# First pair in a new order, two buffers for the up products' results, and other orders of copies and sums in steps 1 and 2

## The edit

For the first pair alone: w_phi comes from the host already as a block-diagonal 128 x 256 array and is split by one ScalarE copy and one VectorE subtraction; k is split ahead of it on VectorE, while q is split by ScalarE and GpSimd. The maximum and subtraction of k go head by head, with a semaphore each; q is projected into a PSUM region of its own, with no wait for k's subtraction, and the warm-up matmuls behind it are 6 instead of 10. A warm-up of 11 matmuls on a zeroed slice stands ahead of everything instead of 7 on the identity. `h_up` gets two buffers, used by turns, so its sums wait for `activate` of step q - 2. In steps 1 and 2 ScalarE's taps, VectorE's sums and `activate`, `g_low`, `w_sums` and `w_low`, and TensorE's transpose of the last pair, stand in other orders. Some attention buffers change their place in SBUF.

```diff
-WARM_UP = 10
+FIRST_WARM_UP = 11
+WARM_UP = 6
...
-        h_up = sb("h_up", [P, 2, block_cols])
+        h_up = sb("h_up", [P, 2, 2, block_cols])
...
+        qT_ps = qn_ps[:, 0:2 * BANK]
+        num_ps = qn_ps[:, 2 * BANK:4 * BANK].rearrange("p (h n) -> p h n", h=2)
+        first_q_ps = qn_ps[:, 4 * BANK - s_tiles * 2 * feat:4 * BANK]
...
-            nc.gpsimd.memset(w_bd_hi[:, :].bitcast(F32), 0.0).then_inc(w_bd_zero, 1)
-            nc.gpsimd.memset(w_bd_lo[:, :].bitcast(F32), 0.0).then_inc(w_bd_zero, 1)
+            nc.gpsimd.memset(k_phi[:, 0, 0, 0, :], 0.0).then_inc(warm_zero, 1)
...
+                if used(2 * p):
+                    pool.wait_ge(qk_hi_ok, 2 * p + w)
+                else:
+                    pool.wait_ge(first_q_hi, 1)
                 nc.gpsimd.tensor_tensor(qk_lo[:, w, 0:seq], qk_raw[:, w, :], qk_hi[:, w, 0:seq].bitcast(F32),
                                         ALU.subtract).then_inc(qk_lo_ok, 1)
...
+            split_lo(0, 1)
...
-            for h in range(2):
-                act.dma_start(w_twice[h * head_dim:(h + 1) * head_dim, :], w_phi[:, :]).then_inc(const_in, 16)
+            act.dma_start(w_bd[:, :], w_phi[:, :]).then_inc(const_in, 16)
...
-                    if h == 0:
+                    if h == 0 and not used(2 * p):
+                        act.wait_ge(first_u_ok, 1)
+                    elif h == 0 or not used(2 * p):
                         act.wait_ge(u_ok, 2 * p + 1)
...
-                if q > 0:
-                    act.wait_ge(g_ok, q)
-                nc.scalar.activation(h_up[:, 1, 0:HALF], up_ps[:, 0, 0:HALF], ACT.Copy).then_inc(tap_ok, 1)
+                if q > 1:
+                    act.wait_ge(g_ok, q - 1)
+                nc.scalar.activation(h_up[:, q % 2, 1, 0:HALF], up_ps[:, 0, 0:HALF], ACT.Copy).then_inc(tap_ok, 1)
...
+            act.wait_ge(warm_zero, 1)
+            nc.scalar.activation(u[0:1, 0, 0:1], k_phi[0:1, 0, 0, 0, 0:1], ACT.Exp)
+            act.wait_ge(const_in, 16)
+            nc.scalar.activation(w_bd_hi[:, :], w_bd[:, :], ACT.Copy).then_inc(w_bd_hi_ok, 1)
+            act.wait_ge(q_in, 16)
+            nc.scalar.activation(qk_hi[:, 1, 0:seq], qk_raw[:, 1, :], ACT.Copy).then_inc(first_q_hi, 1)
             k_features(0)
...
             tap(1, 0)
             tap(1, 1)
+            tap(1, 2)
             g_split(0)
+            keep_c21(1)
             keep_xT(last_pair)
             w_split(3, 0)
-            tap(1, 2)
-            keep_c21(1)
...
+                if q == 2:
+                    tap(q, 1)
                 if st.fresh(q - 1):
                     d_split(q - 1)
                 if change:
                     xo_split(x + 1, B21)
-                if real:
+                if real and q > 2:
...
-            def split_first(w):
-
-                dve.wait_ge((k_in, q_in)[w], 16)
-                nc.vector.tensor_copy(qk_hi[:, w, 0:seq], qk_raw[:, w, :]).then_inc(qk_hi_ok, 1)
-                dve.wait_ge(qk_hi_ok, w + 1)
-                nc.vector.tensor_tensor(qk_lo[:, w, 0:seq], qk_raw[:, w, :],
-                                        qk_hi[:, w, 0:seq].bitcast(F32), ALU.subtract).then_inc(qk_lo_ok, 1)
+            def split_first():
+
+                dve.wait_ge(k_in, 16)
+                nc.vector.tensor_copy(qk_hi[:, 0, 0:seq], qk_raw[:, 0, :]).then_inc(qk_hi_ok, 1)
+                dve.wait_ge(qk_hi_ok, 1)
+                nc.vector.tensor_tensor(qk_lo[:, 0, 0:seq], qk_raw[:, 0, :],
+                                        qk_hi[:, 0, 0:seq].bitcast(F32), ALU.subtract).then_inc(first_k_lo, 1)
+
+            def subtract_first_max():
+
+                def heads(ap):
+                    return ap.rearrange("p (t h) f -> p t h f", h=2)
+
+                proj = heads(proj_ps[0:S_TILE, 0:s_tiles * 2 * feat].rearrange("p (a f) -> p a f", f=feat))
+                dve.wait_ge(proj_ok, 1)
+                for h in range(2):
+                    top = row_max[:, 0, h * s_tiles:(h + 1) * s_tiles]
+                    nc.vector.tensor_reduce(top, proj[:, :, h, :], AX_X, ALU.max, apply_absolute_value=True
+                                            ).then_inc((first_max_ok, max_ok)[h], 1)
+                    dve.wait_ge((first_max_ok, max_ok)[h], 1)
+                    nc.vector.tensor_tensor(heads(u[:, :, :])[:, :, h, :], proj[:, :, h, :],
+                                            top.unsqueeze(2).to_broadcast([S_TILE, s_tiles, feat]),
+                                            ALU.subtract).then_inc((first_u_ok, u_ok)[h], 1)
 
             def subtract_max(p, w):
 
                 n = 2 * p + w + 1
-                proj = proj_ps[0:S_TILE, 0:s_tiles * 2 * feat].rearrange("p (a f) -> p a f", f=feat)
+                of = proj_ps[:, 0:s_tiles * 2 * feat] if used(2 * p) else first_q_ps
+                proj = of[0:S_TILE, :].rearrange("p (a f) -> p a f", f=feat)
...
-                subtract_max(p, 0)
+                if first:
+                    subtract_first_max()
+                else:
+                    subtract_max(p, 0)
...
             def keep_c11(q):
-                if q > 0:
-                    dve.wait_ge(g_ok, q)
+                if q > 1:
+                    dve.wait_ge(g_ok, q - 1)
                 dve.wait_ge(tap_ok, TAPS * q + 1)
                 dve.wait_ge(prod_ok, PRODS * q + 2)
-                nc.vector.tensor_tensor(h_up[:, 0, 0:HALF], taps[:, 0, :], up_ps[:, 1, 0:HALF], ALU.add
+                nc.vector.tensor_tensor(h_up[:, q % 2, 0, 0:HALF], taps[:, 0, :], up_ps[:, 1, 0:HALF], ALU.add
...
-            split_first(0)
-            dve.wait_ge(const_in, 32)
-            dve.wait_ge(w_bd_zero, 2)
-            for h in range(2):
-                rows, cols = slice(h * head_dim, (h + 1) * head_dim), slice(h * feat, (h + 1) * feat)
-                nc.vector.tensor_copy(w_bd_hi[rows, cols], w_twice[rows, :]).then_inc(w_bd_hi_ok, 1)
-            for h in range(2):
-                rows, cols = slice(h * head_dim, (h + 1) * head_dim), slice(h * feat, (h + 1) * feat)
-                dve.wait_ge(w_bd_hi_ok, h + 1)
-                nc.vector.tensor_tensor(w_bd_lo[rows, cols], w_twice[rows, :],
-                                        w_bd_hi[rows, cols].bitcast(F32), ALU.subtract).then_inc(w_bd_ok, 1)
-            split_first(1)
+            split_first()
+            dve.wait_ge(w_bd_hi_ok, 1)
+            nc.vector.tensor_tensor(w_bd_lo[:, :], w_bd[:, :], w_bd_hi[:, :].bitcast(F32), ALU.subtract
+                                    ).then_inc(w_bd_ok, 1)
             pair(0, first=True)
...
+            normalise(last_pair, 1)
+            keep_c11(1)
             activate(0)
-            keep_c11(1)
-            normalise(last_pair, 1)
-            g_low(0)
             w_sums(3)
             keep_c22(1)
-            w_low(3, 0)
+            g_low(0)
             keep_c12(1)
             clip(1)
+            w_low(3, 0)
...
+                if q == 2:
+                    keep_c11(q)
                 activate(q - 1)
-                if real:
+                if real and q > 2:
                     keep_c11(q)
                 g_low(q - 1)
...
+                if q == 2:
+                    keep_c22(q)
                 if st.fresh(q + 2):
...
-                pe.wait_ge(qk_lo_ok, 2 * p + w + 1)
                 if used(2 * p + w):
+                    pe.wait_ge(qk_lo_ok, 2 * p + w)
+                else:
+                    pe.wait_ge(first_k_lo, 1)
+                if used(2 * p):
                     pe.wait_ge(u_ok, 2 * p + w)
+                of = proj_ps if used(2 * p) or w == 0 else first_q_ps
                 for t in range(s_tiles):
                     cols = slice(t * S_TILE, (t + 1) * S_TILE)
-                    last = product(proj_ps[0:S_TILE, t * 2 * feat:(t + 1) * 2 * feat],
+                    last = product(of[0:S_TILE, t * 2 * feat:(t + 1) * 2 * feat],
                                    [(qk_hi[:, w, cols], qk_lo[:, w, cols], w_bd_hi[:, :], w_bd_lo[:, :])])
...
                 project(p, 0)
-                if first:
-                    warm_up(WARM_UP)
-                else:
+                if not first:
                     transpose_q(p - 1, 1)
                     numerators(p - 1, 0)
                     numerators(p - 1, 1)
                 project(p, 1)
-                if not first:
+                if first:
+                    warm_up(WARM_UP)
+                else:
                     transpose_x(p - 1)
...
+            pe.wait_ge(warm_zero, 1)
+            for _ in range(FIRST_WARM_UP):
+                nc.tensor.matmul(qT_ps[:, 0:P], k_phi[:, 0, 0, 0, :], k_phi[:, 0, 0, 0, :], start=True, stop=True)
+            pe.wait_ge(w_bd_ok, 1)
+            pe.wait_ge(pads_ok, 6)
             pe.wait_ge(ident_ok, 2)
-            warm_up(WARM_UP - 3)
-            pe.wait_ge(w_bd_ok, 2)
-            pe.wait_ge(pads_ok, 6)
             pair(0, first=True)
...
             up_fifth(1)
+            up_seventh(1)
             transpose_x(last_pair)
```

(60 more changed lines are left out.)

## What the kernel has to compute

```python
def phi(x):                                   # q, k: 4 x 8 heads x 576 x 64
    proj = einsum('bhsd,df->bhsf', x, w_phi)  # w_phi: 64 x 128
    proj = proj - max(abs(proj), axis=-1, keepdims=True)
    return concatenate([exp(proj), exp(-proj)], axis=-1)
kv  = einsum('bhsf,bhsd->bhfd', phi(k), v)
z   = sum(phi(k), axis=2)
num = einsum('bhsf,bhfd->bhsd', phi(q), kv)
den = einsum('bhsf,bhf->bhs', phi(q), z)[..., None] + 1e-06
x   = (num / den), heads put side by side     # 2304 tokens x 512
h = x @ w_in;  g = where(h > 0, h, exp(min(h, 0)) - 1);  x = g @ w_out    # d_ff 2048
h = x @ w_in2; g = h * clip(h + 3, 0, 6) / 6;            out = g @ w_out2
```

## Baseline

| | |
|---|---|
| time, median of 3 runs | 996.5 us (996.39 to 998.09) |
| the profiled execution | 996.87 us, span 995.0 us |
| TensorE busy | 984.6 us (99%) |
| VectorE, ScalarE, GpSimd busy | 537.6, 411.0, 84.1 us |
| up products (L1034), down products (L1060) | 2016 and 2304 matmuls |

### Profiler output for the unedited kernel

One profiled execution on the slowest core, in us unless ns is written; L12 is line 12 of the kernel. 1 busy time (PEld: TensorE's weight loads), 2 busy tenths in 40 slices (PEclk: granted clock), 3 DMA queues, 4 the chain that ended last, 5 costly groups with the idle time before them and its releaser, 6 DMA issues.

```text
span 995.0 us, 15773 instructions
## 1 busy us (share of the span) xinstructions
PE 984.6 (99%) x6354; PEld 929.2 (93%) x6354; DVE 537.6 (54%) x645; ACT 411.0 (41%) x554; POOL 84.1 (8%) x68
## 2 busy tenths in 40 slices
PE   8999999999999999999999999999999999999998
PEld 8999999998899999999999999999999999999997
DVE  5666666665757644356353577666643335433332
ACT  2444445554544533324332355545443234433322
POOL 1221275550000000000000000000000000000000
PEclk9999999999999999999999999999999999999999
DMA  2322221255575766445463434765874653637311
GB/s 78 103 67 71 71 71 46 65 213 202 205 271 211 276 276 231 155 195 190 159 232 127 192 138 171 261 235 222 322 297 161 255 200 150 232 125 288 136 66 64
DMA packets 43573, 174.92 MB, mean 176 GB/s; under 512 B 21376, under 2 KB 21504, under 8 KB 31232
## 3 DMA queue, kind: packets, MB, share of 16 engines
q1 hardware_dynamic: 43360, 174.11, 46.9%
q10 hardware_dynamic: 160, 0.07, 0.0%
HBM read 123.31 MB, written 50.86 MB: 175 GB/s over the span
## 4 chain that ended last, share of the span: by engine, by line
PE 95%; DVE 2%; ACT 1%; issue 0%; DMA 0%; ACTq 0%; DVEq 0%
PE out_ps L1060 40%; PE up_ps L1034 34%; PE kv_ps L970 7%; PE num_ps L993 6%; PE proj_ps L945 6%; PE qT_ps L982 2%; PE qT_ps L1003 1%; DMA w_twice<-w_phi 0%; DVE t_up L809 0%; ACT t_up L549 0%; ACT g_hi L561 0%; DVE g_lo L817 0%; DVE t_up L826 0%; ACT xo_hi L518 0%; ACT qT_phi L490 0%
## 5 line engine op out<-in xcount | busy, mean ns | idle before, releaser
L1034 PE MATMUL up_ps<-xo_hi,w_ring 128*128 128x384 f32 x1344 | 375.2, 336 | 2.6 <-DVE h_up L833 1.1
L1060 PE MATMUL out_ps<-g_hi,d_ring 128*128 128x512 f32 (+1 forms) x1536 | 332.1, 338 | 0.0
L1060 PEld LDWEIGHTS out_ps<-g_hi,d_ring 128*128 128x128 f32 x1536 | 253.1, 188 | 26.8
L1034 PEld LDWEIGHTS up_ps<-xo_hi,w_ring 128*128 128x128 f32 x1344 | 246.2, 188 | 8.7 <-issue 4.6
L1034 PE MATMUL up_ps<-xo_lo,w_ring 128*128 128x384 f32 x672 | 225.9, 336 | 0.0
L1060 PE MATMUL out_ps<-g_lo,d_ring 128*128 128x512 f32 (+1 forms) x768 | 198.1, 339 | 0.0
L568 ACT ACTIVATE taps<-up_ps 128x384 f32<-128x384 f32 x144 | 70.6, 490 | 201.7 <-PE up_ps L1034 200.9
L1060 PEld LDWEIGHTS out_ps<-g_lo,d_ring 128*128 128x128 f32 x768 | 131.2, 188 | 17.0
L1034 PEld LDWEIGHTS up_ps<-xo_lo,w_ring 128*128 128x128 f32 x672 | 126.1, 188 | 4.5
L817 DVE TENSOR_TENSOR g_lo<-t_up,g_hi 128x1536 fp32r<-128x1536 f32 x48 | 84.4, 1758 | 45.4 <-ACT g_hi L561 45.4
L844 DVE TENSOR_TENSOR h_up<-taps,up_ps 128x384 f32<-128x384 f32 x48 | 26.6, 554 | 122.0 <-PE up_ps L1034 121.9
(11 more groups left out here) (76 smaller groups left out, 887.2 us busy)
## 6 DMA issues: line engine op xcount, KB each, us to landing
w_ring<-up_split SPq DMA_DIRECT2D x32, 1792.0 KB, 7.8
d_ring<-down_split SPq DMA_DIRECT2D x32, 1024.0 KB, 7.9
up_split<-w_ring SPq DMA_DIRECT2D x16, 1792.0 KB, 6.7
down_split<-d_ring SPq DMA_DIRECT2D x16, 1024.0 KB, 9.1
qk_raw<-qk SPq DMA_DIRECT2D x32, 288.0 KB, 4.4
w_raw<-w_up SPq DMA_DIRECT2D x16, 512.0 KB, 9.0
d_raw<-w_down SPq DMA_DIRECT2D x16, 512.0 KB, 7.0
v_ones<-v SPq DMA_DIRECT2D x32, 145.0 KB
```

The costliest lines, as they stand in the source:

```text
L1034: last = nc.tensor.matmul(up_ps[:, bank, 0:HALF], w_ring[:, q % RING, s, cols], o[:, b, k, :], start=(first and m == 0), stop=(m == 5), sk ...
L1060: last = nc.tensor.matmul(out_ps[:, at:at + piece.stop - piece.start], d_ring[:, q % RING, s, r, cols], g[:, q % 2, r, piece], start=(i == ...
```

## Measured

The edit hardly moved the run time (-0.36%).

The change makes the kernel faster by 3.6 us, 0.4% of its time: 992.88 us, median of 7 runs (991.99 to 993.93), against 996.5 us (995.26 to 998.09, 7 runs). The ratio is 0.9964, 95% interval [0.9953, 0.9974]. The profiled execution took 993.62 us, span 991.8 us. The forecast was 990.5 us.

What follows compares the result with a forecast made beforehand. The kernel was taken as bound by TensorE, busy 99% of the span. Savings of 4.2 us (first pair) and 1.8 us (steps 1 and 2) sum to 6.0 us: 996.5 - 6.0 = 990.5 us, range 988.9 to 992.4.

Steps and rivals of the forecast that it cites:

- both parts of the gain: 4.2 us saved in the first pair and 1.8 us in steps 1 and 2, 6.0 us together.
- all pairs behind the first start that much earlier, since TensorE is unbroken there: Pairs behind the first: the first pair's 4.2 us saving was to carry through whole.
- The first pair, forecast 4.2 us: From first projection to key-value products: their end was to move from 19.59 to 15.4 us.
- The pace of the first projection: First pair: longer warm-up lets the first projection take 2.01 instead of 3.56 us; slow pace loses 1.5 us, giving 992.0 us.
- Steps 1 and 2, forecast 1.8 us: With two buffers the sums go ahead of the activation, winning back TensorE's waits there, 1.8 us.
- two of the three rows of waits: TensorE in steps 1 and 2: waits of 1.1 us for h_up and 0.7 us for a tap, expected back.
- The fear that a later activation would make the down products wait for g_lo: Steps 1 and 2: some 8 us lost over two steps, ending at 998.5 us; slower was given chance 0.03.
- In later steps the second buffer brought nothing: Steps after 2: program order keeps the old sequence, so the second buffer was to bring no gain.

## Afterwards

### Why the prediction was wrong

The direction was right and both parts of the gain are real. The time, 992.88 us, lies above the forecast range of 988.9 to 992.4 us. One step of the argument did not hold, and that is the largest of several shortfalls.

**The step that failed: "all pairs behind the first start that much earlier, since TensorE is unbroken there".** They start earlier only if what they wait for comes earlier too. TensorE gains 3.4 us in the first pair, but 1.5 us of that are gone when pair 2 begins. Pair 2's k is loaded on the sync queue behind two loads of 512 KB of weights that are not needed for a long time. In the profiled execution of the changed kernel it was issued at 21.19 us, 3.3 us earlier than before, but landed 6.1 us later, at 27.32 us, only 1.9 us earlier than before. VectorE waited 3.42 us for it before it could go on to the maximum and subtraction that TensorE needs, and TensorE waited 1.1 us for these. With pair 2's k and q loaded ahead of the weights, and nothing else changed, VectorE did not wait, TensorE's wait was gone, the 3.6 us of the first pair were still whole behind pair 2, and the kernel took 991.97 us in a spread of 0.3 us: inside the forecast range. This is the main cause of the shortfall.

The size of this loss varies. It was 1.5 us in the profiled execution, which took 993.62 us, but two of the seven runs of the changed kernel took 991.99 us, no more than with the load moved, and by the medians the loss is 0.9 us. The time missed the range by 0.5 us. So the 0.8 us missing in the first pair or the 0.7 us of pace, both below, would each by itself have brought it in too.

The Trainium skill, page "DMA: Bandwidth & Descriptors", section "Queues, rings and completion order", states that on each DMA engine the descriptors are consumed in the order of the ring. The traces fit that but do not show that it sets the length: k landed 6.1 us after its own issue behind the weights and 5.0 us ahead of them, but behind the same weights it took only 4.8 us in the kernel before. Of the 4.3 us by which the move made k land sooner, 3.2 us come from its earlier issue.

The warning stood in the trace of before. VectorE's cast of that k had a wait of 1.92 us for the same load, at 29.27 us. It cost TensorE nothing there, so the list of TensorE's waits does not show it. In a kernel with the old code in the first pair the cast started 0.8 us later, and TensorE lost 1.0 us. So the slack under the forecast shift was nearly nothing, and this should have been asked: which wait becomes TensorE's when TensorE comes 3.4 us earlier?

**The first pair, forecast 4.2 us, measured 3.4 us.** Each link of the chain was right and a little small. The first projection came at 6.06 us and took 2.17 us (forecast 6.0 and 2.01), a half maximum and a half subtraction 0.84 and 0.83 us instead of 0.75, a head's exponentials 1.38 instead of 1.31 us, and some 0.2 us passed in issue between engines. The key-value products then took 4.69 instead of 4.44 us. Issue was put at nothing in the forecast.

**The pace of the first projection, forecast as 1.5 us to be won, was right.** It won 1.4 us (3.56 to 2.17 us). In the kernel with the early load and 7 instead of 11 warm-up matmuls, a wait of 1.7 us stands before the first projection and it takes 3.55 instead of 2.04 us; the median rises from 991.97 to 993.48 us (on two chips), and the key-value products come 1.6 us later in the traces. Whether the wait or the shorter warm-up does it is not separated. Nor does the longer warm-up give the full pace from the first matmul on in every execution: in the kernel with the first pair's part alone the projection took 2.43 us, with no wait before it, as its first matmuls started 0.21 us apart. The matmuls of 256 columns start every 0.21 us in the slow projection, which is the 1.2 GHz level (256 / 1.2 GHz), and every 0.12 us at the other level, although the granted clock in the profile's rows reads 1.00 for both stretches. The Trainium skill, page "TensorE: Matmul & The Clock Gate", section "Wait — 56ns, not 53.3ns?", gives N / 1.2 GHz from start to start for a cold array and N / 2.4 GHz plus about 2.5 ns for a warm one; for 256 columns the estimate from it is 213 and 109 ns, beside 0.21 and 0.12 us in the traces, so the full pace is here a tenth slower than by that figure.

**Steps 1 and 2, forecast 1.8 us, gave 2.2 us.** The same 2.2 us come out in the changed kernel and in one that has this part alone. TensorE's waits there fell from 2.5 to 0.8 us, which is 1.7 us; the other 0.5 us stands in no row of waits. That the forecast came so near is in part luck: it took two of the three rows of waits, 1.8 us, as gone whole and the third as staying, while in fact 0.8 us of waits stayed and the third row shrank from 0.7 to 0.3 us. The fear that a later activation would make the down products wait for g_lo, by some 8 us, did not come true. The g_lo of step 0 was computed at 241.6 to 243.4 us, 0.4 us later than before, and the down products started at 245.1 us, 3.1 us earlier, without a wait: the slack shrank, but held. In later steps the second buffer brought nothing: with one buffer and the old orders the shift falls by 0.6 us over them, with two by 0.7 us.

**What the forecast did not think of: a tenth of a per cent of pace, 0.7 us.** The change takes kv, den and x_rows out of their old place, so that all buffers behind them stand 1034 words lower. Behind step 2 the matmuls run slower in sum by 0.7 us over some 740 us, with no wait of TensorE. The forecast put this at nothing. All five kernels with the moved buffers and no pad show it, by 0.6 to 0.7 us, with one buffer of h_up or two. With 10 unused words ahead of them, which restores the old place modulo 4096 bytes (modulo 2048 bytes for the buffers behind the second one of h_up, which moves them by another 6144), the loss falls to 0.16 us, and nearly all of that comes within 8 us behind step 2; from there on 0.02 us are lost instead of 0.6 us. This rests on one profiled execution with the padding. Which operand it is, and how the pace depends on the address, was not tried.

For the changed kernel the account is 3.4 - 1.5 - 0.3 + 2.2 - 0.7 = 3.1 us, beside 3.2 us between the two spans and 3.6 us between the medians. The 0.3 us lost over pairs 2 to 15 stay unexplained: neither the early load nor the 10 words remove them. The medians lie 0.4 us further apart than the profiled executions because that of the changed kernel took 0.7 us more than its median, and that of the kernel before only 0.4 us more. Some executions of the kernel before may lose time to the load of pair 2's k as well: with that load moved ahead in it, the median fell by 0.6 us (ratio 0.9991 [0.9982, 1.0]), which alone is not clear.

### What to carry to other kernels

A gain at the start of a pipeline arrives at the end only if everything that the later stages wait for moves with it. So look, for each stage behind the gain, at the engine that feeds the bottleneck, not at the bottleneck alone: a wait of that engine for a transfer that today costs nothing is where a faster start can be lost. And put what is needed soon ahead of large transfers that are not; here this took a few lines and also took the spread of the times from 1.9 to 0.3 us.

### What the runs showed of the hardware

- The place of buffers in SBUF changed the pace of a matmul stream by about 0.1% (0.6 us of 730 us), with no wait in the profile; with 10 unused words of padding ahead of them 0.02 us of it was left, in one profiled execution.
- A wait of 1.7 us of TensorE ahead of 15 matmuls of 256 columns, after a warm-up of 3.35 us, went with half the pace for all 15 (3.55 against 2.04 us), while the granted clock in the rows read 1.00. After a warm-up of some 5 us with no wait behind it, the same 15 took 2.04 to 2.43 us.
- Where that wait stands, the times fall into two groups 1.5 us apart: 991.9 and 993.5 us with the short warm-up, 995.1 and 996.7 us in the kernel before with the early load. That is just the difference between the two paces of the first projection. The profiled executions of both kernels lie in the upper group and show 3.55 us or so for it; that the lower group is the one in which the projection ran at full pace was not seen in a trace and stays argued.
- The same load of 288 KB, behind the same 1 MB of other loads on one queue, landed 4.8 us after its issue in one kernel and 5.5 to 6.1 us after it in three others that differ in code and in the place of buffers. Why is open.
